# Attention with two dense layers on one core: order and signalling of SyncE's transfer requests

### What is the reference?

```python
q_rot, k_rot = rotate(q), rotate(k)
scores = (1 / sqrt(64)) * matmul(q_rot, k_rot.transpose(0, 1, 3, 2))
attn = exp(scores - max(scores)); attn = attn / (sum(attn) + 1e-9)
x = matmul(attn, v)                    # (2, 8, 576, 64) -> (1152, 512)
h = x @ w_in;  x = (h * 1 / (1 + exp(-h))) @ w_out         # 512 -> 2048 -> 512
h = x @ w_in2; x = where(h > 0, h, exp(min(h, 0)) - 1) @ w_out2
```

### What does the change do?

- Queries and keys have semaphores of their own (q_placed, k_placed in place of placed_in), and TensorE waits for both. A load of raw keys waits for the placing of keys alone, one of raw queries for that of queries alone.
- Before the loop: the weights of unit 4 (RING = 4) are requested after the first placing of pair 4 and the k_both copies of head 8; the weights of units 5 and 6 are requested after the second placing of pair 4, and ahead of values 4, queries 6 and keys 6. Before, all three units stood behind those loads.
- In the loop, the weights of unit n + 7 are requested first in turn n. The rest is spread: the copies for q_two of head i + 1 at j = 0 and for k_both at j = 4, keys of head i + 2 at j = 6, q_one of head i + 2 at j = 7, raw keys of pair p + 2 at j = 0 and raw queries at j = 2 of an even head. Before, all but the values stood at j = 7, ahead of the weights.
- ScalarE makes the high part of keys of pair 5 in turn n = 6 instead of 4, GpSimd the low part in turn 7 instead of 5.

```diff
--- before.py
+++ after.py
@@ -172,7 +172,8 @@
         first_q_hi, first_q_lo = sem("first_q_hi"), sem("first_q_lo")
         k_hi_done, q_hi_done, v_hi_done = sem("k_hi_done"), sem("q_hi_done"), sem("v_hi_done")
         k_lo_done, q_lo_done, v_lo_done = sem("k_lo_done"), sem("q_lo_done"), sem("v_lo_done")
-        placed_in = [sem("placed_in_a"), sem("placed_in_b")]
+        q_placed = [sem("q_placed_a"), sem("q_placed_b")]
+        k_placed = [sem("k_placed_a"), sem("k_placed_b")]
         both_in = sem("both_in")
         scored, max_done, exp_done, transposed = sem("scored"), sem("max_done"), sem("exp_done"), sem("transposed")
         end_transposed = sem("end_transposed")
@@ -193,8 +194,11 @@
 
 
 
-        def placed_count(r):
-            return 16 * (5 * min(r, 7) + 3 * max(r - 7, 0) + 2 * max(min(r - 3, 4), 0))
+        def q_count(r):
+            return 16 * (3 * r + 2 * max(min(r - 3, 4), 0))
+        def k_count(r):
+            return 16 * 2 * min(r, 7)
 
         block = ctx.enter_context(nc.Block())
 
@@ -202,61 +206,78 @@
 
         @block.sync
         def _(sp):
-            def raw_free(r, first_roped):
+            def load_keys(r):
                 if r == 2:
-                    sp.wait_ge(first_roped, 1)
+                    sp.wait_ge(first_k_roped, 1)
                 elif r > 2:
-                    sp.wait_ge(placed_in[0], placed_count(r - 2))
-                    sp.wait_ge(placed_in[1], placed_count(r - 2))
-            def load_keys(r):
-                raw_free(r, first_k_roped)
+                    sp.wait_ge(k_placed[0], k_count(r - 2))
+                    sp.wait_ge(k_placed[1], k_count(r - 2))
                 sp.dma_start(k_raw[r % 2][:, :, :], k[r * P:(r + 1) * P, :].rearrange("p (a n) -> p a n", a=2)) \
                     .then_inc(k_in[r % 2], 16)
 
             def load_queries(r):
-                raw_free(r, first_q_roped)
+                if r == 2:
+                    sp.wait_ge(first_q_roped, 1)
+                elif r > 2:
+                    sp.wait_ge(q_placed[0], q_count(r - 2))
+                    sp.wait_ge(q_placed[1], q_count(r - 2))
                 sp.dma_start(q_raw[r % 2][:, :, :], q[r * P:(r + 1) * P, :].rearrange("p (a n) -> p a n", a=2)) \
                     .then_inc(q_in[r % 2], 16)
 
-            def place(r, par):
-                i, s = 2 * r + par, 2 * r + par
+            def place_q_one(r, par):
+                i, ready = 2 * r + par, q_placed[par]
                 rows, others = rows_of[par], other_rows_of[par]
-                ready = placed_in[par]
+                q_hi = pieces(q_raw[r % 2][rows, 1, :], i // H)
                 sp.wait_ge(q_lo_done, r)
                 sp.wait_ge(scored, QN * (i - 1))
-                q_hi, q_lo = pieces(q_raw[r % 2][rows, 1, :], i // H), pieces(q_raw[r % 2][rows, 0, :], i // H)
                 sp.dma_start(placed(q_one[par], i, rows).bitcast(F32), q_hi).then_inc(ready, 16)
                 sp.dma_start(placed(q_one[par], i, others).bitcast(F32), q_hi).then_inc(ready, 16)
+            def place_q_two(r, par):
+                i, ready = 2 * r + par, q_placed[par]
+                rows, others = rows_of[par], other_rows_of[par]
+                q_lo = q_raw[r % 2][rows, 0, :]
+                sp.wait_ge(q_lo_done, r)
+                sp.wait_ge(scored, QN * (i - 1))
                 if i // H == 1:
-                    q_lo = q_raw[r % 2][rows, 0, :]
                     sp.dma_start(ends_of(q_two[par][rows, 0:CT]).bitcast(F32), ends_of(q_lo)).then_inc(ready, 16)
                     sp.dma_start(q_two[par][rows, BOTH].bitcast(F32), q_lo[:, P:P + D]).then_inc(ready, 16)
                     sp.dma_start(q_two[par][others, BOTH_OTHER].bitcast(F32), q_lo[:, P + D:2 * P]) \
                         .then_inc(ready, 16)
                 else:
                     sp.dma_start(q_two[par][rows, 0:CT].bitcast(F32), q_lo).then_inc(ready, 16)
-                if r < 8:
-                    sp.wait_ge(k_lo_done, r)
-                    sp.dma_start(k_st[rows, s % SLOTS, :].bitcast(F32), k_raw[r % 2][rows, 1, :]).then_inc(ready, 16)
-                    sp.dma_start(k_st[others, s % SLOTS, :].bitcast(F32), k_raw[r % 2][rows, 0, :]).then_inc(ready, 16)
-                if i == H:
-                    sp.dma_start(k_both[rows, :].bitcast(F32), k_raw[r % 2][rows, 1, :]).then_inc(both_in, 16)
-                    sp.dma_start(k_both[others, :].bitcast(F32), k_st[rows, 0, :].bitcast(F32)).then_inc(both_in, 16)
+            def place_keys(r, par):
+                i, ready = 2 * r + par, k_placed[par]
+                rows, others = rows_of[par], other_rows_of[par]
+                sp.wait_ge(k_lo_done, r)
+                sp.wait_ge(scored, QN * (i - 1))
+                sp.dma_start(k_st[rows, i % SLOTS, :].bitcast(F32), k_raw[r % 2][rows, 1, :]).then_inc(ready, 16)
+                sp.dma_start(k_st[others, i % SLOTS, :].bitcast(F32), k_raw[r % 2][rows, 0, :]).then_inc(ready, 16)
 
             def place_both(i):
                 par = i % 2
                 rows, others = rows_of[par], other_rows_of[par]
-                sp.wait_ge(scored, QN * (i - 1) + 2)
-                sp.wait_ge(placed_in[par], placed_count(i // 2))
-                sp.dma_start(k_both[rows, :].bitcast(F32), k_st[rows, i % SLOTS, :].bitcast(F32)) \
-                    .then_inc(both_in, 16)
+                if i == H:
+                    sp.wait_ge(k_lo_done, i // 2)
+                    sp.dma_start(k_both[rows, :].bitcast(F32), k_raw[i // 2 % 2][rows, 1, :]).then_inc(both_in, 16)
+                else:
+                    sp.wait_ge(scored, QN * (i - 1) + 2)
+                    sp.wait_ge(k_placed[par], k_count(i // 2))
+                    sp.dma_start(k_both[rows, :].bitcast(F32), k_st[rows, i % SLOTS, :].bitcast(F32)) \
+                        .then_inc(both_in, 16)
                 sp.dma_start(k_both[others, :].bitcast(F32), k_st[rows, i % H, :].bitcast(F32)) \
                     .then_inc(both_in, 16)
+            def place(r, par):
+                place_q_one(r, par)
+                place_q_two(r, par)
+                place_keys(r, par)
 
             def load_values(r):
                 if r >= 1:
@@ -285,30 +306,43 @@
                 load_unit(n)
             load_queries(2)
             load_keys(2)
-            for p in range(4):
-                place(p + 1, 0)
-                place(p + 1, 1)
-                load_values(p + 1)
-                load_queries(p + 3)
-                load_keys(p + 3)
-            for n in range(RING, RING + AHEAD):
+            for r in range(1, 4):
+                place(r, 0)
+                place(r, 1)
+                load_values(r)
+                load_queries(r + 2)
+                load_keys(r + 2)
+            place(4, 0)
+            place_both(H)
+            load_unit(RING)
+            place(4, 1)
+            for n in range(RING + 1, RING + AHEAD):
                 load_unit(n)
+            load_values(4)
+            load_queries(6)
+            load_keys(6)
             for n in range(ALL_UNITS):
                 i, j = H + n // 8, n % 8
                 p = i // 2
-                if j == 7 and H < i + 1 < 2 * H:
-                    place_both(i + 1)
-                if i % 2 == 0 and j == 6 and p + 1 < 8:
-                    load_values(p + 1)
-                if j == 7 and p + 1 < ITERS // 2:
-                    place(p + 1, i % 2)
-                    if i % 2:
-                        if p + 3 < ITERS // 2:
-                            load_queries(p + 3)
-                        if p + 3 < 8:
-                            load_keys(p + 3)
                 if n + RING + AHEAD < ALL_UNITS:
                     load_unit(n + RING + AHEAD)
+                if j == 0 and H < i < ITERS - 1:
+                    place_q_two((i + 1) // 2, (i + 1) % 2)
+                if i % 2 == 0 and i > H and p + 2 < ITERS // 2:
+                    if j == 0 and p + 2 < 8:
+                        load_keys(p + 2)
+                    if j == 2:
+                        load_queries(p + 2)
+                if j == 4 and H < i + 1 < 2 * H:
+                    place_both(i + 1)
+                if p + 1 < ITERS // 2:
+                    if j == 6 and p + 1 < 8:
+                        place_keys(p + 1, i % 2)
+                        if i % 2 == 0:
+                            load_values(p + 1)
+                    if j == 7:
+                        place_q_one(p + 1, i % 2)
             for par in range(2):
                 sp.wait_ge(stored[par], 16 * CHUNKS * KT // 2)
 
@@ -422,7 +456,7 @@
                     nc.gpsimd.memset(q_one[n][:, PADS].bitcast(F32), 0.0).then_inc(pads_zero, 1)
                 if n == 4:
                     queries_lo(5)
-                if n == 5:
+                if n == 7:
                     keys_lo(5)
                 if i % 2 == 0:
                     if j == 5 and p < 8:
@@ -634,7 +668,7 @@
                     output_hi(p - 1)
```

(5 more changed lines are left out.)

### What does the profiler show before the change?

One profiled execution on the slowest core, in us unless ns is written; L12 is line 12 of the kernel. 1 busy time (PEld: TensorE's weight loads), 2 busy tenths in 40 slices (PEclk: granted clock), 3 DMA queues, 4 the chain that ended last, 5 costly groups with the idle time before them and its releaser, 6 DMA issues.

```text
span 555.3 us, 9179 instructions
## 1 busy us (share of the span) xinstructions
PE 530.9 (96%) x3228; PEld 522.9 (94%) x3228; DVE 282.8 (51%) x515; ACT 343.8 (62%) x726; POOL 347.5 (63%) x285
## 2 busy tenths in 40 slices
PE   1878899999999999999999999999999999999997
PEld 1777889999999999999999999999999999999997
DVE  5788855634359853436563337783234540067400
ACT  3899877756467865548775557775455663266531
POOL 5998979839846656645655654444454566656652
PEclk9999999999999999999999999999999999999999
DMA  8676654565564455453334432434434443434440
GB/s 316 198 229 193 152 185 129 175 204 143 156 187 142 136 147 178 139 146 108 118 105 153 119 117 94 117 110 116 115 105 127 118 133 131 132 115 132 134 143 28
DMA packets 45788, 79.50 MB, mean 143 GB/s; under 512 B 6832, under 2 KB 14384, under 8 KB 45744
## 3 DMA queue, kind: packets, MB, share of 16 engines
q1 hardware_dynamic: 44016, 76.57, 46.4%
q10 hardware_dynamic: 1728, 2.36, 1.2%
HBM read 63.57 MB, written 2.36 MB: 119 GB/s over the span
## 4 chain that ended last, share of the span: by engine, by line
PE 88%; ACT 3%; DMA 2%; SPq 2%; issue 2%; DVE 1%; POOL 0%; ACTq 0%; DVEq 0%
PE banks L997 70%; PE banks L927 5%; PE banks L907 3%; PE banks L913 3%; PE banks L963 3%; PE banks L956 2%; ACT prob L487 1%; PE banks L938 1%; DMA w_raw<-w 1%; DMA k_raw<-k 1%; DVE neg_max L664 1%; PE banks L975 1%; DMA k_st<-k_raw 0%; PE banks L965 0%; ACT q_raw L472 0%
## 5 line engine op out<-in xcount | busy, mean ns | idle before, releaser
L369 POOL TENSOR_TENSOR w_lo<-w_raw,w_hi 128x512 fp32r<-128x512 f32 x192 | 247.4, 1291 | 189.6 <-ACT w_hi L530 189.4
L530 ACT CAST w_hi<-w_raw 128x512 fp32r<-128x512 f32 x189 | 117.6, 624 | 50.8 <-PE banks L997 41.3
L997 PE MATMUL banks<-x_lo,w_hi 128*128 128x384 f32 x384 | 129.7, 338 | 1.5 <-DVE g_lo L753 1.4
L997 PE MATMUL banks<-g_lo,w_hi 128*128 128x384 f32 x384 | 129.0, 336 | 0.0
L997 PE MATMUL banks<-x_hi,w_lo 128*128 128x384 f32 x384 | 128.6, 335 | 0.0
L997 PE MATMUL banks<-g_hi,w_lo 128*128 128x384 f32 x384 | 128.5, 335 | 0.0
L997 PE MATMUL banks<-x_hi,w_hi 128*128 128x384 f32 x384 | 128.5, 335 | 0.0
L997 PE MATMUL banks<-g_hi,w_hi 128*128 128x384 f32 x384 | 128.4, 334 | 0.0
L664 DVE TENSOR_REDUCE neg_max<-banks 128x1 f32<-128x576 f32 x72 | 54.2, 753 | 63.4 <-PE banks L913 62.5
L542 ACT ACTIVATE act_buf<-banks 128x384 f32<-128x384 f32 x96 | 47.3, 493 | 55.6 <-PE banks L997 55.1
L997 PEld LDWEIGHTS banks<-x_lo,w_hi 128*128 128x128 f32 x384 | 72.1, 188 | 3.4 <-issue 1.8
(11 more groups left out here) (83 smaller groups left out, 670.5 us busy)
## 6 DMA issues: line engine op xcount, KB each, us to landing
w_raw<-w SPq DMA_DIRECT2D x192, 256.0 KB, 2.6
q_raw<-q SPq DMA_DIRECT2D x11, 384.0 KB, 3.2
q_one<-q_raw SPq DMA_DIRECT2D x44, 96.0 KB, 2.6
k_raw<-k SPq DMA_DIRECT2D x7, 576.0 KB, 5.7
k_st<-k_raw SPq DMA_DIRECT2D x28, 144.0 KB, 2.4
v_raw<-v SPq DMA_DIRECT2D x8, 320.0 KB, 3.1
out<-act_buf ACTq DMA_DIRECT2D x12, 192.0 KB, 2.8
k_both<-k_st SPq DMA_DIRECT2D x15, 144.0 KB, 3.3
```

What stands on the lines that cost most here:

```text
L369: nc.gpsimd.tensor_tensor(w_st[LO][:, slot, :], w_raw[:, slot, :], w_st[HI][:, slot, :].bitcast(F32), ALU.subtract).then_inc(w_lo_done, 1)
L530: nc.scalar.copy(w_st[HI][:, slot, :], w_raw[:, slot, :]).then_inc(w_hi_done, 1)
L997: last = nc.tensor.matmul(dst, w_st[wp][:, slot, m * P:(m + 1) * P], src[xp][:, tile, :], start=start and n == 0, stop=stop and n == 2)
```

### How fast was the old version?

| what | before |
|---|---|
| median of 3 runs | 556.49 us |
| profiled execution, its own time | 557.09 us |
| its span in the trace | 555.3 us |
| TensorE matmul busy | 530.9 us, 96% |
| ScalarE busy | 343.8 us, 62% |
| GpSimd busy | 347.5 us, 63% |
| VectorE busy | 282.8 us, 51% |
| queue of SyncE's transfers, share of 16 DMA engines' span | 46.4% |
| granted TensorE clock, mean | 1.0 |

### What did the forecast say?

TensorE was taken to set the time from about 84 us; 2.0 us of ScalarE relief could return only TensorE's 1.4 us of gaps, less 0.2, so 556.5 - 1.2 = 555.3 us, range 553.9 to 557.0.

### Faster or slower?

The kernel needs nearly the same time, 0.21% less.

| | before | after |
|---|---|---|
| median | 556.4 us (12 runs) | 555.77 us (12 runs) |
| lowest, highest | 555.88, 557.59 us | 554.93, 556.69 us |
| ratio after to before, 95% interval | | 0.9979 (0.9969 to 0.9989) |
| profiled execution, its own time | 557.09 us | 555.34 us |
| its span in the trace | 555.3 us | 553.5 us |

The ratio is 1.2 us of 556.4 (0.6 to 1.7 us). The medians alone differ by 0.6 us and the means by 0.9 us, so the size is less certain than the sign.

The account below looks back on a forecast made before the run.

Parts of the forecast that it names:

- largest term: Passage from attention to dense layers: unit 4 requested some 5 us earlier, so ScalarE's 1.3 us wait for its weights goes.
- From 84 us on TensorE sets the time: From about 84 us TensorE's matmul chain is unbroken; earlier weights inside the loop cannot shorten it, spreading copies worth about nothing.
- The keys' high part, 0.72 us, leaves ScalarE's busiest stretch ahead of the last gap.: High part of keys 5, 0.72 us on ScalarE, moves out of the busiest stretch before the gap ending at 83.84 us.
- the forecast's way to the slower side: In the loop, keys or weights come late, three units of lead run out, TensorE stalls 1 to 2 us each; 558.5 us, slower-side chance 0.11.
- TensorE's gaps: Three gaps before 84 us, 1.4 us together; only these plus a few tenths of restarts can be given back; first probably stays.

### Why the time came out as forecast, and the forecast's reasons only in part

The forecast was 555.3 us (553.9 to 557.0), most likely within 0.3% of before; measured were 555.77 us, a ratio of 0.9979 (0.9969 to 0.9989) or 1.2 us. The number came in, but in part by luck: its largest term failed, and stalls that it did not know of took that term's place.

The main cause of the gain is the removal of two stalls of TensorE where the dense layers begin, 0.51 us at 82 us and 0.34 us at 105 us in the second trace of the kernel before. The later split of the keys of pair 5 takes away the first one, and, with the old order of requests in the loop, the second one too; the loop's new order takes away the second one alone. Together the two make a new stall of 0.44 us at 104 us. Timed alone, the later split is worth 0.8 us (0.2 to 1.3), the loop's order, with the separate semaphores, 1.1 us (0.4 to 1.6), and the weights ahead (units 4 to 6 requested earlier, before the loop) nothing that can be seen (at most 0.5 us). These stalls add up to 0.4 us of the 1.2; where the rest comes from is open. The kernel before was traced twice: the forecast was read from the first trace, and the second came with the experiments. In what follows, the stretch is the time from the matmul at about 74.5 us to the first of the last 765 matmuls, which holds the same TensorE work in every kernel. Point by point:

- *"From 84 us on TensorE sets the time, so spreading the copies in the loop is worth about nothing."* For the end of the kernel this holds: the last 765 matmuls take 133.13 us before and after. For the first units it was wrong. With the loop's new order alone the kernel measured 0.9981 (0.9971 to 0.9992). The stall at 105 us lies inside the loop: in the kernel before, SyncE issues nine copies at about 0.6 us each (one took 1.1), from 89.5 us on, ahead of the request for unit 14, which goes out at 95.77 us (second trace); ScalarE waits 1.27 us for these weights and TensorE stalls. The step failed because the first trace had no stall there. In that execution TensorE had lost 1.9 us just before, at 77 to 84 us, and ScalarE's wait for unit 14 was 0.93 us and cost TensorE nothing; that the earlier loss gave the room is argued from these two traces. That a stall does not show in one trace does not mean that the kernel has none; another one ahead of it can hide it.

- *"SyncE asks for unit 4 late; ScalarE waits 1.3 us for it; asking earlier gives that back"*, the largest term. It failed. With these requests ahead alone, which asks for unit 4 at 61.22 us, the ratio is 1.0000 (0.9991 to 1.0009). (The full change asks 8.5 us earlier than before, and not some 5.) The wait was in the first trace of before, where one request for keys held SyncE 1.19 us; in the second trace of the same kernel the same request took 0.38 us, unit 4 was requested 0.81 us earlier, was in use 5.5 us later and not 6.11, and ScalarE did not wait. Two further kernels with the old order before the loop (keys split later alone; loop order alone) had at most 0.2 us of it. The execution whose trace the forecast was read from took 557.09 us, above the median of 556.4 by 0.7 us, and that was a sign. It was slower than most, but no freak: 19 of 79 timed executions of the kernel before took 557 us or more. So did 2 of 11 with the weights ahead alone, and none of 61 of the kernels with the keys moved, the loop's new order or both. No trace beyond the first shows what such a slower execution does.

- *"The keys' high part, 0.72 us, leaves ScalarE's busiest stretch ahead of the last gap."* Right, and the one term that carried, also in executions without the 1.3 us wait: alone the later split measured 0.9986 (0.9977 to 0.9996), or 0.8 us. ScalarE works in order; with the keys' part moved, the values' high part and the evictions behind it come earlier. The stall at 82 us (84 us in the first trace) is gone in all four kernels that have the keys moved, and it is there in all five other traces, those of the kernel before among them. By the Trainium skill, "PSUM — Partial Sum Buffer", section "Engine vs sequencer instructions", the queues of ScalarE, VectorE and GpSimd are strictly first in, first out. The traces agree: the eviction stood at 80.01 us behind both parts and at 79.27 us behind the values' part alone. The forecast left out that the keys' low part, on GpSimd, moves as well. With it out of the way the low part of unit 9 ends at 88.05 us and not at 89.09, SyncE asks for unit 14 at 94.26 us and not at 95.77, and the stall at 105 us is gone too (later split alone against the second trace of before; stretch 342.72 against 343.51 us).

- *"SyncE stops in turn 6 for the low part of keys 5, which moved later; the lead runs out and TensorE stalls"*, the forecast's way to the slower side. It happened, once, at 104 us, and cost 0.44 us and not 1 to 2. SyncE stands 3.6 us until GpSimd's low part is done at 91.54 us, copies the keys from 91.56 us and asks for unit 14 at 93.34 us; ScalarE waits 1.39 us for it. With these copies put behind unit 14, and nothing else changed, the kernel took 554.95 us, ratio 0.9964 (0.9952 to 0.9976), against 0.9979 (0.9969 to 0.9989) for the full change. The intervals overlap, but in the trace the stall is gone and the stretch is 0.56 us shorter. By the Trainium skill, "DMA: Bandwidth & Descriptors", section "Anatomy of one DMA — SWDGE (gpsimd) path", a semaphore wait is spent on the issuing sequencer, before dispatch. That section follows a request of GpSimd; for SyncE's requests the trace agrees: nothing behind the wait was issued before 91.56 us. With the old loop's order the same later keys left no stall: there the copies of queries come first, so that SyncE does not stand still, and unit 14, though asked for only at 94.26 us, was in use after 3.4 us. In the full change it is requested right behind the two copies of keys and the values' load and took 4.7 us to be in use. How the 0.44 us divide between the late request and this slow landing was not separated; putting the copies behind it mends both.

So the forecast took 1.3 us for the weights and 0.7 us for the keys, cut them to 1.2 us of TensorE's gaps, and met 1.2 us made of other things. The traces give 0.51 and 0.34 us for two stalls, less 0.44 us for the new one, together 0.4 us (stretch 343.51 us in the second trace of before, 343.12 us after); against the first trace of before it is 1.57 us (344.69 us). The timed 1.2 us lies between the two. That fits a kernel before whose weights arrive with hardly any margin, so that in some executions, as in the first trace, the stalls are longer. This is argued and was not shown, since only one or two executions of a kernel have a trace.

### What carries over to other kernels?

When the effect sought is 2 us of 556, one trace of the kernel before is one draw: compare its own time with the median, and trace the same kernel again before a single wait is made the main term. And look how many timed executions are about as slow as the traced one: here about one in four took 557 us or more, so that the trace showed neither the usual case nor a freak. In a queue that takes its requests in order, the most urgent transfer goes ahead of any request that waits for another engine; when work is moved later on one engine, look at who waits for it in such a queue, and at what comes earlier behind the gap it leaves. A stall can hide the next one, and two edits that each take a stall away need not add up: here the later keys and the loop's new order made a third one together.

### What did the runs show that was not expected?

The time SyncE needs for one request varied between executions of the same kernel: the request for the keys of pair 6 took 1.19 us in one trace and 0.38 us in the next. In the full change unit 14's weights took 4.72 us to land (median of all units 2.7 us) when requested right behind two copies of keys and the values' load; in the kernel before, traced again, they took about 2.9 us (requested at 95.77 us, in use at 98.67 us). And the slow executions went without their cause being seen: the slowest execution of the kernel before was 557.6 to 558.8 us in each of four sets of runs, that of every kernel with the keys moved or the loop's new order at most 556.8 us. The smallest spread was that of the kernel with the keys of head 10 copied behind unit 14, 0.7 us over six runs. Having no stall left in the trace is not enough for that: the later keys alone have none either, and spread over 1.75 us in eleven runs.
